# Mixture-of-experts pair on one core: the first mixture's last layer-2 block without split operands

**Profile.** How to read it: one execution, slowest core, us unless ns; L and a number is a source line. 1 busy time by engine, 2 the same in 40 slices (tenths; PEclk the granted TensorE clock), 3 DMA queues, 4 the chain that set the end, 5 groups by cost and what they waited for, 6 DMA issues and landing times.

```text
span 1893.3 us, 35212 instructions
## 1 busy us (share of the span) xinstructions
PE 1844.0 (97%) x12542; PEld 1739.2 (92%) x12542; DVE 1240.5 (66%) x2265; ACT 757.4 (40%) x1295; POOL 1236.8 (65%) x912
## 2 busy tenths in 40 slices
PE   9999999999999999999999999999999998999997
PEld 7789989999988999999989999999988998888997
DVE  4887666555565778777866777787777675533533
ACT  3533343333333544444444544544444444223221
POOL 5887787888893767777668978677676777111111
PEclk9999999999999999999999999999999998999999
DMA  9886777677757676766666677767766873412752
GB/s 246 226 252 223 228 242 233 224 238 239 239 187 242 212 235 205 235 221 214 220 214 196 222 230 221 229 202 232 225 210 196 268 261 134 142 37 81 260 175 68
DMA packets 265612, 395.96 MB, mean 209 GB/s; under 512 B 19262, under 2 KB 134718, under 8 KB 265344
## 3 DMA queue, kind: packets, MB, share of 16 engines
q1 hardware_dynamic: 260432, 378.59, 63.4%
q0 software_dynamic: 5040, 15.51, 2.5%
HBM read 270.39 MB, written 124.69 MB: 209 GB/s over the span
## 4 chain that ended last, share of the span: by engine, by line
PE 86%; POOL 3%; issue 2%; DVE 1%; DMA 1%; ACT 1%; SPq 0%; POOLq 0%; DVEq 0%; ACTq 0%
PE bank L2269 8%; PE bank L2272 8%; PE bank L2271 8%; PE bank L2241 8%; PE bank L2243 8%; PE bank L2244 8%; PE bank L2307 4%; PE bank L2088 4%; PE bank L2089 4%; PE bank L2090 4%; PE bank L2065 3%; PE bank L2069 3%; PE bank L2067 3%; PE bank L2336 2%; PE bank L2337 2%; PE bank L2338 2%
## 5 line engine op out<-in xcount | busy, mean ns | idle before, releaser
L829 POOL TENSOR_TENSOR BW<-stage,BW 128x512 fp32r<-128x512 f32 x224 | 318.9, 1424 | 142.3 <-ACT BW L1086 142.0
L1792 DVE SCALAR_TENSOR_TENSOR acc<-bank,Pw,acc 128x256 f32<-128x256 f32 x648 | 299.4, 480 | 151.4 <-PE bank L2272 148.2
L2269 PE MATMUL bank<-BW,OH 128*128 128x256 f32 x1344 | 381.2, 284 | 8.6 <-issue 8.4
L2272 PE MATMUL bank<-BW,OL 128*128 128x256 f32 x1344 | 380.3, 283 | 0.0
L2271 PE MATMUL bank<-BW,OH 128*128 128x256 f32 x1344 | 380.1, 283 | 0.0
L2269 PEld LDWEIGHTS bank<-BW,OH 128*128 128x128 f32 x1344 | 256.2, 191 | 10.9 <-issue 10.9
L2272 PEld LDWEIGHTS bank<-BW,OL 128*128 128x128 f32 x1344 | 257.1, 191 | 0.0
L2271 PEld LDWEIGHTS bank<-BW,OH 128*128 128x128 f32 x1344 | 256.5, 191 | 0.0
L2241 PE MATMUL bank<-XHa,BW 128*128 128x384 f32 x640 | 216.3, 338 | 2.9 <-issue 2.0
L2243 PE MATMUL bank<-XLa,BW 128*128 128x384 f32 x640 | 215.3, 336 | 0.0
L2244 PE MATMUL bank<-XHa,BW 128*128 128x384 f32 x640 | 215.1, 336 | 0.0
(11 more groups left out here) (264 smaller groups left out, 4486.7 us busy)
## 6 DMA issues: line engine op xcount, KB each, us to landing
BW<-kept SPq DMA_DIRECT2D x192, 512.0 KB, 5.5
sorted_rows<-blank SPq DMA_DIRECT2D x147, 257.0 KB, 6.1
stage<-sums SPq DMA_DIRECT2D x128, 256.0 KB, 4.8
stage<-in_moe_w SPq DMA_DIRECT2D x96, 256.0 KB, 5.2
w1raw<-in_moe_w SPq DMA_DIRECT2D x32, 512.0 KB, 4.0
w2raw<-in_moe_w SPq DMA_DIRECT2D x32, 512.0 KB, 4.6
kept<-W1H SPq DMA_DIRECT2D x32, 512.0 KB, 3.9
kept<-W1L SPq DMA_DIRECT2D x32, 512.0 KB, 2.8
```

What stands on the lines that cost most here:

```text
L829: nc.gpsimd.tensor_tensor(BL[i][:, D:2 * D], stage[STAGES[s]][:, :, :].rearrange("p r f -> p (r f)"), BH[i][:, D:2 * D].bitcast(F32), ALU. ...
L1792: ins = nc.vector.scalar_tensor_tensor(tile, psum, weight, tile, ALU.mult, ALU.add)
L2269: mm(dst, OH[o][:, col, tok], BH[w][:, w2], start=(i < 2 and u == 0), stop=False, skip_group_check=True)
L2272: last = mm(dst, OL[o][:, col, tok], BH[w][:, w2], start=False, stop=(u == 1), skip_group_check=True)
```

**Starting point.**

| what | value |
|---|---|
| time, median of 3 | 1900.74 us (1896.85 to 1901.93) |
| profiled execution | 1894.97 us, span 1893.3 us |
| TensorE busy, share of the span | 97% |
| VectorE busy | 66% |
| ScalarE busy | 40% |
| GpSimd busy | 65% |
| mean granted TensorE clock | 0.99 of full speed |

**Reference program.**

```python
# first mixture: N, D, E, F = 2304, 512, 8, 1024
logits = x @ w_gate
P = np.exp(logits - logits.max())
for _ in range(8):
    P /= P.sum(1, keepdims=True) + 1e-09
    P /= P.sum(0, keepdims=True) + 1e-09
    P *= N / E
for e in range(E):
    h = np.maximum(x @ w1[e], 0.0)
    ye = h @ w2[e]
    out += P[:, e:e + 1] * ye
# second mixture, on that out
expert_idx = np.argmax(x @ w_gate, axis=1)
for e in range(E):
    mask = expert_idx == e
    xe = x[mask]
    h = np.maximum(xe @ w1[e], 0.0)
    out[mask] = gate_w[mask, None] * (h @ w2[e])
```

**Patch.** The last layer 2 gets a function of its own, `last_back`: it multiplies the unsplit operands and the unsplit weights where they were staged, two full fp32 matmuls for an output tile instead of six fp32r ones, and the splits for it on ScalarE, GpSimd and VectorE are gone. ScalarE applies three ReLUs in place for it. Staged weights of its slots 3 to 6 are now loaded when the matmuls of an earlier slot have ended. Before each of its slots 0 to 5 stands a `hidden2` block, and the last two blocks move. The fourth sum `SV` of that layer goes from GpSimd to VectorE. `place_rows` is cut in two and moves from slot 0 to slots 5 and 6 of its periods. The last quarter of the lead expert's second weight is loaded one period sooner.

```diff
--- before.py
+++ after.py
@@ -599,6 +599,8 @@
                     sp.wait_ge(s_w1l, 3 * KS)
                 elif s < 3:
                     sp.wait_ge(s_bl, SLOTS * (n - 2) + (3, 6, 5)[s] + 1)
+                elif fixed(n, LAST):
+                    sp.wait_ge(s_m, 21 * (n - 1) + 3 * (0, 1, 2, 4)[s - 3] + 3)
                 else:
                     sp.wait_ge(s_bl, SLOTS * (n - 1) + (0, 1, 2, 4)[s - 3] + 1)
                 dst, done = stage[STAGES[s]][:, :, :], s_stage[STAGES[s]]
@@ -742,8 +744,8 @@
             load_pair(2, E - 1, 0, {0: lambda: hidden_part(0), 1: lambda: hidden_part(1), 3: lambda: hidden_part(2),
                                     5: lambda: hidden_part(3)})
             load_pair(2, E - 1, 1, {0: lambda: output_part(0), 2: lambda: output_part(1), 4: lambda: output_part(2),
-                                    5: second_tile})
-            load_pair(3, 0, 0, {0: lambda: output_part(3)})
+                                    5: second_tile, 6: lambda: output_part(3)})
+            load_pair(3, 0, 0)
             load_expert(1, (s_q[4], 2 * LAST))
             sp.wait_ge(s_rl, 2)
             sp.wait_ge(s_bounds, 1)
@@ -842,7 +844,7 @@
                 src = V22[:, h:h + 2, :] if i == 1 else (SU, SV, SU, SV)[i - 2][:, :, :]
                 nc.gpsimd.tensor_tensor(lo, src, hi, ALU.subtract).then_inc(s_olp, 1)
 
-            def place_rows(m):
+            def number_rows(m):
                 pool.wait_ge(s_slot, m + 1)
                 if m in (1, 2, 4):
                     part = (1, 2, 4).index(m) + 1
@@ -850,6 +852,8 @@
                 at = m * TPB % TS
                 nc.gpsimd.tensor_copy(accs[m // 2][:, at:at + TPB, D + 1:ROW].bitcast(I32),
                                       ids[:, m * TPB:(m + 1) * TPB].unsqueeze(2)).then_inc(s_row, 1)
+
+            def place_rows(m):
                 pool.wait_ge(s_row, m + 1)
                 for t in range(m * TPB, (m + 1) * TPB):
                     nc.gpsimd.indirect_dma_start(
@@ -942,7 +946,7 @@
                         op_lo(m, 1 - h, s + 1)
                     if m is not None and s == 3:
                         hidden_sum(m, 1 - h)
-                    if (not fixed(n, LAST) or s + 2 < SLOTS) and not (fixed(n, 0) and s + 2 < SLOTS):
+                    if not (fixed(n, 0) and s + 2 < SLOTS) and not (fixed(n, LAST - 1) and s + 2 >= SLOTS):
                         bundle_lo(*ahead(n, s))
                     if sb == 2 and fixed(e, 0) and h == 0 and s == 0:
                         next_x(2, 4)
@@ -951,12 +955,16 @@
                             x_term(2, ((0, 0), (0, 5), (0, 6), (1, 0)).index((h, s)))
                         if h == 1 and s > 4:
                             next_x(2, s - 3)
-                    if (e, h, s) == (5, 0, 0):
+                    if (e, h, s) == (5, 0, 5):
                         if sb == 1:
                             pool.wait_ge(s_tab, 16)
                             pool.wait_ge(s_fill[0], 16 * TPB * E)
+                        number_rows(2 * sb - 2)
+                    if (e, h, s) == (5, 0, 6):
                         place_rows(2 * sb - 2)
-                    if (e, h, s) == (6, 0, 0):
+                    if (e, h, s) == (6, 0, 5):
+                        number_rows(2 * sb - 1)
+                    if (e, h, s) == (6, 0, 6):
                         place_rows(2 * sb - 1)
 
             for sb in (1, 2):
@@ -971,13 +979,14 @@
                     nc.gpsimd.dma_start(nxt[:, :], sorted_rows[bass.ds(row0, P), :]).then_inc(s_xs, 16)
                 for h in range(NH):
                     period(sb, E - 1, h)
-            period(3, 0, 0)
 
             for j in range(F // P):
                 pool.wait_ge(s_w2hi, j + 1)
                 nc.gpsimd.tensor_tensor(WbL[0][:, j, :], Wb[0][:, j, :], WbH[0][j][:, :].bitcast(F32),
                                         ALU.subtract).then_inc(s_w2lo, 1)
+            number_rows(NG - 2)
             place_rows(NG - 2)
+            number_rows(NG - 1)
             place_rows(NG - 1)
             pool.wait_ge(s_scat, 16 * NT)
             pool.wait_ge(s_bounds, 1)
@@ -1237,7 +1246,6 @@
 
                 n = pair_no(sb, e, h)
                 m = None if fixed(n, 0) else n - 1
-                real = not fixed(n, LAST)
                 for s in range(SLOTS):
                     if m is not None and s < SLOTS - 1:
                         op_hi(m, 1 - h, s + 1)
@@ -1247,25 +1255,29 @@
                     if sb == 2 and fixed(e, 0) and h == 0 and s == 0:
                         x_hi(2, 5)
                         x_hi(2, 6)
-                    if real and s == 0 and (e, h) in ((3, 1), (5, 1)):
+                    if s == 0 and (e, h) in ((3, 1), (5, 1)):
                         routing_exp(2 * sb - 2 + e // 5)
-                    if real and s == 3:
+                    if s == 3:
                         relu_21(n, h, 0)
-                    if real and s in (0, 3):
+                    if s in (0, 3):
                         copy_1(2 * n + s // 3, s // 3)
-                    if real and s in (0, 4):
+                    if s in (0, 4):
                         copy_5(2 * n + s // 4)
-                    if real and s in (1, 4):
+                    if s in (1, 4):
                         copy_2(2 * n + s // 4, s // 4)
-                    if (real or s + 2 < SLOTS) and not (fixed(n, 0) and s + 2 < SLOTS):
+                    if not (fixed(n, 0) and s + 2 < SLOTS) and not (fixed(n, LAST - 1) and s + 2 >= SLOTS):
                         bundle_hi(*ahead(n, s))
-                    if real and s == SLOTS - 1:
-                        op_hi(n, h, 0)
+                    if s == SLOTS - 1:
+                        if fixed(n, LAST - 1):
+                            act.wait_ge(s_v12, 2 * LAST)
+                            nc.scalar.activation(V12[:, h:h + 2, :], V12[:, h:h + 2, :], ACT.Relu).then_inc(s_ophi, 1)
+                        else:
+                            op_hi(n, h, 0)
                         relu_21(n, h, 1)
                     if sb == 1 and fixed(e, E - 1) and h == 1 and s > 3:
                         for i in ((0,), (1, 2), (3, 4))[s - 4]:
                             x_hi(2, i)
-                    if real and s == 2:
+                    if s == 2:
                         for r, _, t, half in TOLD:
                             if r == e * NH + h and half == 0:
                                 tile_copy(TS * (sb - 1) + t)
@@ -1274,7 +1286,10 @@
                 for e in range(E):
                     for h in range(NH):
                         period(sb, e, h)
-            period(3, 0, 0)
+            act.wait_ge(s_v22, 2 * LAST)
+            nc.scalar.activation(V22[:, 1:3, :], V22[:, 1:3, :], ACT.Relu).then_inc(s_ophi, 1)
+            act.wait_ge(s_s, 4 * LAST - 3)
+            nc.scalar.activation(V11[:, 1:3, :], V11[:, 1:3, :], ACT.Relu).then_inc(s_ophi, 1)
 
             def relu2_hi(i, halves):
                 for g in halves:
@@ -1763,8 +1778,12 @@
                     out, raw, other, op = SV, V22[:, part, :], SU[:, :, :], ALU.subtract
                 if i == 4:
                     dve.wait_ge(s_s, 4 * m + 2)
-                    dve.wait_ge(s_olp, 5 * m + 2)
+                    dve.wait_ge(*((s_m, 21 * m + 9) if fixed(m, LAST - 1) else (s_olp, 5 * m + 2)))
                     out, raw, other, op = SU, V12[:, part, :], SV[:, :, :], ALU.add
+                if i == 5:
+                    dve.wait_ge(s_s, 4 * m + 3)
+                    dve.wait_ge(s_m, 21 * m + 12)
+                    out, raw, other, op = SV, V22[:, part, :], V21[:, part, :], ALU.subtract
                 nc.vector.scalar_tensor_tensor(out[:, :, :], raw, 0.0, other, ALU.max, op).then_inc(s_s, 1)
 
             def op_lo(m, h, i):
@@ -1803,9 +1822,9 @@
                             collect(*pair_before(sb, e, h), s - 1)
                         elif not fixed(m, 0):
                             collect(*pair_before(*pair_before(sb, e, h)), SLOTS - 1)
-                        if s < 3:
+                        if s < (3 if real else 4):
                             hidden_sum(m, 1 - h, s + 2)
-                        if s == 5:
+                        if real and s == 5:
                             op_lo(m, 1 - h, 6)
                     if fixed(n, 0):
                         if s < 2:
@@ -1822,7 +1841,7 @@
                         write_22(n, h, s // 5)
                     if real and s in (2, 6):
                         write_12(n, h, s // 6)
-                    if real and s == SLOTS - 1:
+                    if real and s == SLOTS - 1 and not fixed(n, LAST - 1):
                         op_lo(n, h, 0)
                     if after and s in after:
                         after[s]()
@@ -2272,6 +2291,25 @@
                         last = mm(dst, OL[o][:, col, tok], BH[w][:, w2], start=False, stop=(u == 1), skip_group_check=True)
                     last.then_inc(s_m, 1)
 
+            def last_back(i, tiles=range(TPB)):
+
```

(37 more changed lines are left out.)

**Outcome.** Change in run time: -1.2%.

The changed kernel took 1874.64 us (median of four runs, 1872.83 to 1875.84) against 1898.8 us before, a ratio of 0.9876 with a 95% interval of 0.9854 to 0.9898: about 24 us, 1.2%, faster. The profiled executions have spans of 1893.3 us before and 1872.3 us after, 21.0 us apart; the one of before (1894.97 us) lies on the short side of that kernel's four runs (1893.01 to 1901.93), so the traces have to account for 21 us and not for 24. The forecast was 1898 us, and faster by over 0.3% had a chance of 0.2.

A forecast was written before the change was run, and what follows sets the result against it. TensorE was taken to bound the kernel nearly everywhere; added work and waits roughly cancelled removed waits up to the logits, then 1.88 us of hidden2 left the path: net 1.8 us shorter, 1898 us, range 1892 to 1903.

The forecast's parts named there:

- the steady periods should stay as they are: Steady periods, before the last period's end at about 1561.1 us: no change in time expected there.
- a danger to later loads: Last expert's weight loads wait for later scatters; with doubled waits at slots 3 to 6, about 1907 us; slower by over 0.3%: 0.08.
- rewritten end: From the last period's end, about 1561.1 us, to the second mixture's first output tile, 1607 us: net 1.8 us shorter.
- Full fp32 matmuls of 256 columns: New last layer 2: 42 matmuls at 0.446 us, 18.7 us, against 14.9 us for 126 split ones, 3.8 us more.
- the two new waits behind operand sums: Last layer 2: two operand sums wait for matmuls reading the old contents; slots 3 and 4 each lose about 1 us.
- TensorE's waits between the slots of before: Last layer 2: waits for split weights, about 0.5 to 0.7 us in each of six, go.
- the last block of the second mixture's layer 1 (`hidden2`): After the logits: this block, 1.88 us at a reduced clock, leaves the path by filling the wait ahead of the last rank.
- One term: Start of the last layer 2: TensorE waited until 1563.68 us for the first operand's split; a hidden2 block fills that, about 2.5 us.
- a wait of up to 1 us for staged weights: Last layer 2, slot 6: a new wait of up to 1 us for its staged weights may come in.

**Why the prediction was wrong.**

**The cause.** The gain is GpSimd's row numbering and scatters taken out of a busy stretch of GpSimd's in-order queue. They stood behind the first two splits of slot 0 in four of the steady periods and held GpSimd for 4.9 us each. The splits behind them were late, VectorE's next operand sum waits for one of these splits, ScalarE waits for that sum and GpSimd for ScalarE, and TensorE stood for 4.3 to 4.5 us each time. With the numbering and scatters alone moved the kernel took 1878.81 us against 1898.01 (ratio 0.9888), and with only them put back in the changed kernel it took 1898.24 against 1898.01 (ratio 1.000). The whole change gave 0.9876.

**It is time on GpSimd that costs, not DMA.** With the rows moved away and 4.4 us of memsets put in their place the kernel took 1894.0 us against 1898.01: about 15 us of the gain lost with no scatter there. With 2.2 us of memsets it took 1879.87 against 1897.72, which the times can't tell from no memsets; in the traces TensorE was busy for 832.46 us of the 840 between 700 and 1540 us, against 835.73 without memsets and 826.77 with 4.4 us of them. So the cost grew with the time taken, faster than in proportion. With rows kept whole in slot 0, but ahead of the two splits, where GpSimd had idled for 4.04 us, it took 1880.15 against 1897.72.

**The failed step: "the steady periods should stay as they are".** The forecast held that TensorE bounds the kernel nearly everywhere, and looked for the change only at the end of the first mixture. It took the moved scatters as neutral, or as a danger to later loads. TensorE's 97% still left 49 us of the span, and the four stalls of over 4 us were to be read in the windows of the kernel before: 15.55 busy us of 20 at 880 to 900 us. The list of waits had "TensorE on VectorE's V, 12.8 us, 4 times" with exactly four `place_rows` in the steady periods. The matching count of four was the clue.

**The clock.** Behind three of the four stalls the granted clock went from 2.4 to 1.2 GHz, costing up to 7 us of full-speed work; in the changed kernel the granted clock stayed full in those four windows. So the stalls' 17.3 us were worth about a third more, and the steady periods ended 20.4 us sooner.

**VectorE was held up in every run that lost the time.** In the kernel before, VectorE's sum of two operands took 4.96 us behind the scatters, against a median of 2.5 us. The Trainium skill, in SBUF — State Buffer, section "SBUF: two separate sides", says that VectorE with two operands from SBUF and a GpSimd operation that reads SBUF exclude each other for a whole instruction. The trace agrees: the sum ended 0.8 us after GpSimd's run of four splits, while the write of V (layer 1's result), which reads one operand from PSUM, took 0.54 to 0.56 us in every case. When the writes were put ahead of this sum the kernel took 1894.76 us against 1898.01, and the waits for V, 12.8 us, came back as 12.4 us of waits for tiles that VectorE collects behind the sum. With the 4.4 us of memsets that sum took at most 2.51 us, but three additions of 128x8 elements took 4.26 us instead of 0.57. A long hold-up alone need not cost much: in the changed kernel VectorE's other sum took up to 4.56 us, and TensorE waited at most 0.8 us for V behind it. What the runs show is that TensorE paid for the time taken from GpSimd ahead of its splits, whichever instruction of VectorE was held up then; whether it would have stood without the hold-ups of VectorE is not shown.

**What was right.** The rewritten end was well sized. From the last period's end to the first output tile it took 42.42 us in place of 43.76, 1.3 us less where 1.8 were forecast. Full fp32 matmuls of 256 columns came every 0.433 us (2.60 us for six) where 0.446 was forecast; the two new waits behind operand sums were 1.00 and 0.72 us where about 1 each was forecast; TensorE's waits between the slots of before, 0.5 to 0.7 us in each of six by the forecast, were 3.7 us in all, in four places, and are gone; and the last block of the second mixture's layer 1 (`hidden2`) left the path. One term was misread: the forecast had TensorE idle from 1561.1 to 1563.68 us before, worth 2.5 us, but it still made the former period's layer 2 and waited only 0.4 us. That the sum still came out near is in part luck: against the missing 2 us stood some 0.5 us from the faster matmuls (42 of them, 0.013 us each), 0.3 us from the shorter new waits, and a wait of up to 1 us for staged weights that did not come. In the times this whole part can't be told from nothing (ratio 1.000, 0.998 to 1.002).

**What stays open.** How much of the loss is the hold-up between VectorE and GpSimd, and how much the plain lateness of the splits, was not separated: no run kept GpSimd's time in the slot and freed VectorE from the hold-up. Why the memsets, 4.4 us against the rows' 4.9, lost some 15 of 19 to 21 us and not all is not shown either. The sooner load of the lead expert's last quarter was not measured by itself; together with the new last layer 2 it gave nothing measurable.

**What to carry to other kernels.**

Work on an engine that is not the bottleneck is free only in its idle gaps: before placing a few microseconds of side work in a queue, look at that engine's timeline and put it in front of an instruction that waits, not behind it. When two runs can't be told apart by their times, compare the busy time of the engine that bounds them over the same stretch. When a diff moves something in a loop, read windows around each occurrence in the profile before, and match the number of occurrences to the counts in the list of waits. If removing a wait only changes which wait is listed, the cause still stands: look at what the new wait stands behind.

**What was not expected of the hardware.**

The numbering of rows, 128x3 elements on GpSimd, took 0.92 us in slot 0 before and 0.19 us at the head of slot 0. The long ones are GpSimd held up in its turn: each of the four in the kernel before started while VectorE made a sum of two operands in SBUF and ended 0.05 us behind it (the first ran from 887.52 to 888.44 us, VectorE's sum to 888.39), and with half the memsets it took 0.92 us in slot 5 too where such a VectorE instruction overlapped.

Three indirect scatters held GpSimd for about 4 us, issue gaps among them, while their transfers landed 5.5 us after issue (median). In the kernel before VectorE's sum did not get its turn between back-to-back GpSimd instructions: started at 894.39 us, it ended only at 899.35, with GpSimd instructions starting at 895.48 and 897.26 in between. With the memsets the same sum got its turn after one split and took 1.96 us. What decides between the two is not shown.
